# Loading and laying out the first queries and keys in two pieces, and waiting for the last stores on VectorE

### What is the reference?

```python
def _attn_ref(q, k, v):                      # q, k, v: (4, 8, 576, 64) f32
    scores = (1.0 / np.sqrt(64)) * np.matmul(q, k.transpose(0, 1, 3, 2))
    pos = np.arange(S)
    rel = pos[:, None] - pos[None, :]
    scores = np.where((rel >= 0) & (rel < 64), scores, -1000000000.0)
    attn = np.exp(scores - np.max(scores, axis=-1, keepdims=True))
    return np.matmul(attn / (np.sum(attn, axis=-1, keepdims=True) + 1e-09), v)

def _moe_ref(x, w_gate, w_val, w_out, rms_g):    # dense: 512 -> 1536 -> 512
    xn = x / np.sqrt(np.mean(x * x, axis=-1, keepdims=True) + 1e-06) * rms_g
    g = xn @ w_gate
    return g * (1.0 / (1.0 + np.exp(-g))) * (xn @ w_val) @ w_out

def _moe2_ref(x, w_gate, w1, w2):                # 8 experts, top 1
    expert_idx = np.argmax(x @ w_gate, axis=1)
    ...
    for e in range(8):
        xe = x[expert_idx == e]
        out[expert_idx == e] = gate_w * (np.maximum(xe @ w1[e], 0.0) @ w2[e])

# reference: attention, heads joined to x (2304, 512), then _moe_ref, then _moe2_ref
```

### What does the change do?

The loads of the first unit's queries and keys are cut into a piece with the first 192 columns (`FIRST`) and one with the other 384 (`REST`). The first pieces are issued by SyncE (queries) and ScalarE (keys), ahead of all else on their queues. VectorE lays out the first unit's queries, the first piece and then the rest, and makes `heads` by four memsets. The mask comes from three selections over all 128 partitions and 192 columns; VectorE copies each half of the partitions from its own columns. GpSimd rounds `ident` into `ident_r`. At the end VectorE waits for the last four scatters; GpSimd waits for none, and its nest of branches is ordered otherwise.

```diff
--- before.py
+++ after.py
@@ -96,6 +96,9 @@
 STRIP_PAIRS = 3, 5, 7
 
 
+FIRST, REST = slice(0, BPJ * WIN), slice(BPJ * WIN, S)
+
+
 
 
 
@@ -180,7 +183,7 @@
         vt = [r.take(f"vt{u}", NBLK - 1, P) for u in range(2)]
         mask = r.take("mask", 1 + BPJ, KEYS, dt=F32R)
         mask_at = r.at
-        mask_raw = r.take("mask_raw", 2, KEYS)
+        mask_raw = r.take("mask_raw", 2, WIN + KEYS)
         r = Region(mask_at)
         pr = [r.take(f"pr{u}", NBLK, KEYS) for u in range(2)]
         pt = r.take("pt", JOBS, BPJ * P)
@@ -270,6 +273,8 @@
         xT_out = [sem(f"xT_out{u}") for u in range(2)]
         xc_in, small_in, sq_step = sem("xc_in"), sem("small_in"), sem("sq_step")
         wrb_in = sem("wrb_in")
+        q_first, k_first, qbd_first = sem("q_first"), sem("k_first"), sem("qbd_first")
+        heads_set = sem("heads_set")
         gv_split, wo_split, xn_scaled, xn_rounded = sem("gv_split"), sem("wo_split"), sem("xn_scaled"), sem("xn_rounded")
         y_stored = sem("y_stored")
         part_in = [sem(f"part_in{i}") for i in range(PARTS)]
@@ -340,6 +345,9 @@
 
         @blk.sync
         def _(sp):
+            sp.dma_start(qraw[0][:, FIRST], qT[0][:, FIRST]).then_inc(q_first, 16)
+            sp.dma_start(qraw[0][:, REST], qT[0][:, REST]).then_inc(q_in[0], 16)
+            sp.dma_start(kt[0][:, REST], kT[0][:, REST]).then_inc(k_in[0], 16)
             for s_ in (y_stored, *xT_out):
                 sp.sem_inc(s_, 16)
 
@@ -373,8 +381,6 @@
                     sp.wait_ge(w_in[i], 16 * c + 16)
                     sp.dma_start(strip_of(GV_raw, c, i), w[c]).then_inc(w_in[i], 16)
 
-            load_q(0, 0)
-            load_k(0, 0)
             load_q(1, 1)
             load_k(1, 1)
             for u in range(2):
@@ -471,32 +477,28 @@
                 pool.wait_ge(blank, steps[0])
 
             g = nc.gpsimd
-            def select(t, wait=True, **what):
-
-                g.affine_select(out=t, in_=t, **what).then_inc(blank, 1)
-                steps[0] += 1
-                if wait:
-                    pool.wait_ge(blank, steps[0])
-
-            for t, x in ((heads, 1.0), (ident, 0.0), (mask_raw, 0.0)):
-                g.memset(t[:], x).then_inc(blank, 1)
+            def select(t, ready=None, **what):
+
+                ins = g.affine_select(out=t, in_=t, **what)
+                if ready is None:
+                    link(ins)
+                else:
+                    ins.then_inc(ready, 1)
+
+            for t in (mask_raw, ident):
+                g.memset(t[:], 0.0).then_inc(blank, 1)
                 steps[0] += 1
             pool.wait_ge(blank, steps[0])
 
-            select(heads[:, 0:1], wait=False, compare_op=ALU.is_ge, fill=0.0, base=HD - 1, pattern=[[0, 1]], channel_multiplier=-1)
-            select(heads[:, 1:2], wait=False, compare_op=ALU.is_ge, fill=0.0, base=-HD, pattern=[[0, 1]], channel_multiplier=1)
+
+            select(mask_raw[:, 0, :], consts, compare_op=ALU.is_ge, fill=MASKED, base=0, pattern=[[-1, WIN + KEYS]],
+                   channel_multiplier=1)
+            select(mask_raw[:, 1, :], compare_op=ALU.is_gt, fill=MASKED, base=0, pattern=[[1, WIN + KEYS]],
+                   channel_multiplier=-1)
+            select(mask_raw[:, 1, :], consts, compare_op=ALU.is_ge, fill=MASKED, base=WIN, pattern=[[-1, WIN + KEYS]],
+                   channel_multiplier=1)
             select(ident[:], compare_op=ALU.not_equal, fill=1.0, base=0, pattern=[[-1, P]], channel_multiplier=1)
-            halves = [slice(a * WIN, (a + 1) * WIN) for a in range(2)]
-            for half in halves:
-
-                select(mask_raw[half, 0, :], compare_op=ALU.is_ge, fill=MASKED, base=0, pattern=[[-1, KEYS]],
-                       channel_multiplier=1)
-
-                select(mask_raw[half, 1, :], compare_op=ALU.is_gt, fill=MASKED, base=0, pattern=[[1, KEYS]],
-                       channel_multiplier=-1)
-            for half in halves:
-                select(mask_raw[half, 1, :], compare_op=ALU.is_ge, fill=MASKED, base=WIN, pattern=[[-1, KEYS]],
-                       channel_multiplier=1)
+            g.tensor_scalar(ident_r[:], ident[:], 1.0, 1.0, ALU.mult, ALU.mult).then_inc(mask_ready, 1)
             g.memset(eps[:], 1e-6).then_inc(consts, 1)
 
 
@@ -550,7 +552,8 @@
                         g.tensor_tensor(ssq[:], ssq[:], sq[:], ALU.add).then_inc(sq_step, 1)
                         pool.wait_ge(sq_step, done((2 * KD - 1) * c + 2 * k + 1))
 
-            lay_out_q(0)
+            pool.wait_ge(heads_set, 4)
+            pool.wait_ge(qbd_ready, done(2))
             lay_out_q(1)
 
             link(g.memset(upper[:], 0.0))
@@ -638,8 +641,6 @@
             pool.wait_ge(ids_ready, 2)
             pool.wait_ge(eid_ready, 2)
             used = used_tiles(pool)
-            def stored(s):
-                pool.wait_ge(o_out[s % DEEP], 16 * (s // DEEP + 1))
 
             for s in range(LEAST):
                 ahead = s + DEEP - 1
@@ -652,22 +653,22 @@
 
             def last_rows(s):
 
-                with pool.If(used > s):
-                    if s + DEEP - 1 < SLOTS:
-                        with pool.If(used > s + DEEP - 1):
-                            gather(s + DEEP - 1)
+                if s + 1 < SLOTS:
+                    with pool.If(used > s + 1):
+                        if s + DEEP - 1 < SLOTS:
+                            with pool.If(used > s + DEEP - 1):
+                                gather(s + DEEP - 1)
+                        scatter(s)
+                        last_rows(s + 1)
+                with pool.If(used == s + 1):
                     scatter(s)
-                    if s + 1 < SLOTS:
-                        last_rows(s + 1)
-                    stored(s)
 
             last_rows(LEAST)
-            for s in range(LEAST - DEEP, LEAST):
-                stored(s)
 
 
         @blk.scalar
         def _(act):
+            act.dma_start(kt[0][:, FIRST], kT[0][:, FIRST]).then_inc(k_first, 16)
             for s_ in (exp_ready, o_copied, misc_read, sig_ready, ysb_ready, hi_ready, xsT_hi_ready, hrow_ready, h2T_hi_ready):
                 act.sem_inc(s_, LEAD)
             for s_ in w_in[0:2]:
@@ -882,8 +883,8 @@
                 nc.tensor.matmul(ps[:, MISC, 0:CH], ones_r[:].bitcast(F32), ssq[:], start=True, stop=True).then_inc(misc_ready, 1)
 
 
-            def scores(j, n, u, b, loads):
-                if b == 0:
+            def scores(j, n, u, b, loads, at=0):
+                if b == at:
                     pe.wait_ge(qbd_ready, done(2 * n + 2))
                     pe.wait_ge(k_in[u], loads)
                 pe.wait_ge(exp_ready, done(j - 2))
@@ -918,10 +919,12 @@
                                                 start=True, stop=True)
                 last.then_inc(o_ready, 1)
 
-            pe.wait_ge(consts, 1)
-            pe.wait_ge(mask_ready, 3)
+            pe.wait_ge(consts, 3)
+            pe.wait_ge(mask_ready, 5)
+            pe.wait_ge(qbd_first, 2)
+            pe.wait_ge(k_first, 16)
             for j, u, b in jobs(0, 2 * JOBS):
-                scores(j, u, u, b, 16)
+                scores(j, u, u, b, 16, 1 - u)
                 if j >= T_LAG:
                     weights_T(*job_before(j, j, T_LAG))
                 if j >= O_LAG:
@@ -1203,10 +1206,28 @@
                 dve.wait_ge(o_ready, done(j - 2))
                 nc.vector.tensor_copy(pt[:, b, :], ps[:, T_BANK + (JOBS * u + b) % 2, 0:BPJ * P]).then_inc(pt_copied, 1)
 
+            def lay_out_first(cols, ready):
+
+                for a in range(2):
+                    nc.vector.tensor_scalar(qbd[0][:, cols.start // WIN:cols.stop // WIN, a * WIN:(a + 1) * WIN],
+                                            qraw[0][:, cols].rearrange("p (i r) -> p i r", r=WIN),
+                                            heads[:, a:a + 1], SCALE, ALU.mult, ALU.mult).then_inc(ready, 1)
+
+            of_half = [(slice(a * WIN, (a + 1) * WIN), slice(a * WIN, a * WIN + KEYS)) for a in range(2)]
+            for a, (half, _) in enumerate(of_half):
+                for b in range(2):
+                    nc.vector.memset(heads[half, b:b + 1], float(a == b)).then_inc(heads_set, 1)
             dve.wait_ge(consts, 1)
-            nc.vector.tensor_copy(mask[:, 0, :], mask_raw[:, 0, :]).then_inc(mask_ready, 1)
-            nc.vector.tensor_copy(mask[:, 1:, :], mask_raw[:, 1:2, :].to_broadcast([P, BPJ, KEYS])).then_inc(mask_ready, 1)
-            nc.vector.tensor_copy(ident_r[:], ident[:]).then_inc(mask_ready, 1)
+            for half, cols in of_half:
+                nc.vector.tensor_copy(mask[half, 0, :], mask_raw[half, 0, cols]).then_inc(mask_ready, 1)
+            dve.wait_ge(heads_set, 4)
+            dve.wait_ge(q_first, 16)
+            lay_out_first(FIRST, qbd_first)
+            dve.wait_ge(consts, 2)
+            for half, cols in of_half:
+                nc.vector.tensor_copy(mask[half, 1:, :], mask_raw[half, 1:2, cols].to_broadcast([WIN, BPJ, KEYS])).then_inc(mask_ready, 1)
```

(5 more changed lines are left out.)

### What did one profiled run look like?

One profiled execution on the slowest core, in us unless ns is written; L12 is line 12 of the kernel. 1 busy time (PEld: TensorE's weight loads), 2 busy tenths in 40 slices (PEclk: granted clock), 3 DMA queues, 4 the chain that ended last, 5 costly groups with the idle time before them and its releaser, 6 DMA issues.

```text
span 848.4 us, 15267 instructions
## 1 busy us (share of the span) xinstructions
PE 822.3 (97%) x4803; PEld 734.6 (87%) x4804; DVE 486.9 (57%) x975; ACT 287.0 (34%) x664; POOL 223.4 (26%) x196
## 2 busy tenths in 40 slices
PE   6998999999999999999999999899999999999995
PEld 6887889999999999999999999798888888888884
DVE  5887832547664865676485758834324645564351
ACT  5766621221122131213213123325325435453430
POOL 5267799403001200300030003150831111110100
PEclk9999999999999999999999999899999999999999
DMA  6897880002002000200200012206264544655100
GB/s 203 251 318 251 302 326 37 1 8 68 1 1 75 1 1 4 75 0 1 75 1 1 1 38 100 99 25 236 80 218 150 188 170 148 242 181 190 53 18 20
DMA packets 38598, 88.22 MB, mean 104 GB/s; under 512 B 4030, under 2 KB 13246, under 8 KB 38016
## 3 DMA queue, kind: packets, MB, share of 16 engines
q1 hardware_dynamic: 33488, 72.89, 25.2%
q0 software_dynamic: 3360, 10.23, 3.4%
q10 hardware_dynamic: 1680, 4.21, 1.4%
HBM read 73.16 MB, written 14.94 MB: 104 GB/s over the span
## 4 chain that ended last, share of the span: by engine, by line
PE 90%; DVE 3%; DMA 2%; issue 1%; ACT 1%; POOL 1%; SPq 0%; POOLq 0%; DVEq 0%; ACTq 0%
PE ps L951 26%; PE ps L953 26%; PE ps L952 26%; PE ps L896 3%; DMA kt<-kT 2%; PE ps L1087 2%; DVE ps L1284 2%; PE ps L916 2%; PE ps L892 1%; PE ps L904 1%; PE ps L1007 1%; PE ps L1124 0%; ACT pr L684 0%; PE ps L882 0%; PE ps L1116 0%
## 5 line engine op out<-in xcount | busy, mean ns | idle before, releaser
L951 PE MATMUL ps<-xn_hi,GV_hi 128*128 128x384 f32 x576 | 196.3, 341 | 0.4 <-issue 0.3
L953 PE MATMUL ps<-xn_hi,GV_lo 128*128 128x384 f32 x576 | 193.9, 337 | 0.0
L952 PE MATMUL ps<-xn_lo,GV_hi 128*128 128x384 f32 x576 | 193.5, 336 | 0.0
L951 PEld LDWEIGHTS ps<-xn_hi,GV_hi 128*128 128x128 f32 x576 | 108.8, 189 | 4.3 <-issue 0.8
L952 PEld LDWEIGHTS ps<-xn_lo,GV_hi 128*128 128x128 f32 x576 | 108.7, 189 | 3.2
L953 PEld LDWEIGHTS ps<-xn_hi,GV_lo 128*128 128x128 f32 x576 | 108.5, 188 | 0.0
L1284 DVE CUSTOM_DVE_ANT_0 ps<-ysb,wrb 128x512 f32<-128x512 f32 x120 | 100.6, 838 | 5.0
L739 ACT ACTIVATE h_hi<-ps 128x384 fp32r<-128x384 f32 x72 | 35.4, 491 | 174.1 <-DVE ps L1254 174.1
L733 ACT ACTIVATE sig<-ps 128x384 f32<-128x384 f32 x72 | 35.4, 492 | 165.6 <-PE ps L953 165.5
L951 PE MATMUL ps<-Wo_hi,h_hi 128*128 128x512 f32 x216 | 84.6, 392 | 2.5 <-DVE h_lo L1257 2.3
L1249 DVE TENSOR_TENSOR silu<-sig,ps 128x384 f32<-128x384 f32 x72 | 39.8, 552 | 81.8 <-ACT sig L733 81.3
(11 more groups left out here) (162 smaller groups left out, 1401.4 us busy)
## 6 DMA issues: line engine op xcount, KB each, us to landing
EW_raw<-w SPq DMA_DIRECT2D x32, 1024.0 KB, 7.1
vt<-vW SPq DMA_DIRECT2D x32, 192.0 KB, 4.6
qraw<-qT SPq DMA_DIRECT2D x16, 288.0 KB, 3.7
kt<-kT SPq DMA_DIRECT2D x16, 288.0 KB, 4.3
xT_rows<-xo SPq DMA_DIRECT2D x16, 288.0 KB, 3.8
y_rows<-ysb SPq DMA_DIRECT2D x6, 768.0 KB, 4.0
xraw<-xT_rows SPq DMA_DIRECT2D x5, 768.0 KB, 5.6
vt<-vW SPq DMA_DIRECT2D x16, 128.0 KB, 4.1
```

Of the source, the lines that this page charges most:

```text
L951: nc.tensor.matmul(out, a_hi, b_hi, start=start, stop=False)
L952: nc.tensor.matmul(out, a_hi, b_lo, start=False, stop=False)
L953: return nc.tensor.matmul(out, a_lo, b_hi, start=False, stop=stop)
```

### How long did it take before?

| | |
|---|---|
| time, median of 3 runs | 853.27 us (850.57 to 854.55) |
| the profiled execution's own time | 850.78 us |
| its span | 848.4 us |
| granted TensorE clock, mean | 0.992 |
| PE busy | 822.3 us (97% of the span) |
| DVE busy | 486.9 us (57%) |
| ACT busy | 287.0 us (34%) |
| POOL busy | 223.4 us (26%) |
| DMA | 88.22 MB, mean 104 GB/s |

### Faster or slower?

The edit saved 0.57% of the run time.

The changed kernel took 847.74 us (median of 4 runs, 847.12 to 849.27), the kernel before in the same comparison 853.07 us (4 runs, 850.57 to 854.55): a ratio of 0.9943, interval 0.9916 to 0.9970. That is 5.3 us less by the medians.

The account below looks back on a forecast made before the run. The prediction took the whole kernel as bound by TensorE, busy 97% of the span. From 853.3 us it took 1.0 for the earlier start and 1.0 for the tail, giving 851.3 us, 8 times in 10 between 848.8 and 854.0.

Parts of the forecast that it names:

- the tail: After the last scatter's landing: about 4.5 us follow it, and 1 us is gained as GpSimd's branches pass before the scatter.
- the level: Base of the sum: the kernel before at 853.3 us, from which 1.0 and 1.0 us were taken.
- The term for the start: At the head: TensorE starts near 5.4 us and not at 6.63, 1.2 us earlier, of which 1.0 us is kept.
- The order of releasers: At the head: VectorE releases TensorE last, after two layouts of about 0.3 us each and two mask copies, 1.1 us.
- Loss in transfers: In attention: where transfers queue, some of the start's 1.2 us may be lost, so 1.0 us is kept.
- GpSimd's branches passed earlier: At the tail: GpSimd's branches now pass before the last scatter; part of the estimated 1 us gain.
- the way to a slower end: At the tail: VectorE's branches end it 1.5 us later than GpSimd did; with start's gain lost, 854.5 us; slower by over 0.5%: 0.05.

Follow-up runs that it names:

- the head's part alone: The changed kernel with the old tail put back (GpSimd waits for the last scatters, old order of branches): 848.71 us, ratio 1.0000 to the kernel before.
- the tail's part alone: The kernel before with only the tail changed (VectorE waits for the last four scatters, new order of branches): 848.98 us, ratio 0.9993.

### Why was the prediction wrong in its time and nearly right in its cause?

The prediction took 1 us for an earlier start and 1 us for the tail off 853.3 us, and gave 851.3 us with a range of 848.8 to 854.0. The measured time was 847.74 us, below the range.

**The main cause of the measured outcome.** The changed kernel ran at its usual level, and the number that the sum started from was not the usual level of the kernel before. In three later comparisons on three chips, 90 runs of the kernel before have a mean of 850.44 us (846.71 to 856.5), and 32 runs of the changed kernel a mean of 847.61 (843.18 to 853.35): the change gives 2.8 us, with a standard error of 0.4. The 847.74 us of the first comparison is where those 32 runs are; its 853.07 us for the kernel before is 2.6 us above the 90. The interval of that comparison (0.9916 to 0.9970) just holds 0.9967, which 2.8 us would be.

**The step that failed: the level.** The sum started at 853.3 us, the median of three runs. Timed again, the same kernel's median was 850.3 us over 90 runs. From 850.3 the same forecast of minus 2 us gives 848.3, and the changed kernel's median in those comparisons was 847.3. The page offered a warning that was not used: the profiled execution took 850.78 us, near the low end of the three timed ones, which were 4 us apart. A range of 2.5 us to either side was too narrow around a base known no better than that. Why the first runs of the kernel before were high stays open. Of all ways to pick four of the 90 runs, under 1 in 100 have a median of 853.07 us or more, and of three runs 1 in 50 one of 853.27 or more. So it was rare luck, or that chip at that time ran the kernel before more slowly. The trace of before is of another execution than these (850.78 us), and no run here tells the two apart.

**The term for the start was too small.** The forecast was TensorE 1.2 us earlier, with 1.0 kept. It started 1.55 us earlier (5.08 us against 6.63). The order of releasers was as forecast: two layouts on VectorE, then two mask copies. What was mis-sized was when they could begin: the layout ran at 3.21 us, not near 3.5, and the three selections took 1.13 us, not 1.65. The two layouts took 0.73 us where 0.6 had been put, the two copies 1.12 where 1.1 had. With the mask alone changed the first matmul came at 5.71 us, so 0.92 us of the gain are the selections' and 0.63 the split load's and the layout's. With VectorE's layout but whole loads it came at 6.42 us, as VectorE stood 1.39 us for the queries.

**Loss in transfers: not shown, and the visible wait was not one.** The forecast kept 1.0 of 1.2 us because transfers queue in attention. The trace seemed to prove more than that: with the early start ScalarE waited 1.5 us for a store, and the dense stage, which follows attention, began only 0.53 us earlier than before (103.52 against 104.05 us). But with ScalarE's 2 MB of weight loads issued ahead of that store, the wait was gone and the time the same (0.9968 against 0.9965 of the kernel before). And with the start put off by 10.4 us, by forty memsets on GpSimd ahead of its first layout, the kernel took 1.0122 of its time, 10.4 us more. A start put off by 5.2 us in the same way cost 3.6 us (2.0 to 5.0), which alone would have misled. By the spans the two delays together passed nine tenths of the shift, so a loss of a tenth or two of 1.55 us is not excluded. The stretch from the first matmul to the first of the dense stage points the same way: in five traces with a late start (6.6 us or later) it was 97.4, 100.5, 96.5, 97.0 and 96.8 us, mean 97.6, and in seven with the early start and its loads in place 98.4, 98.6, 95.2, 97.5, 97.2, 98.0 and 99.5, mean 97.8. Single traces differ by up to 5 us there for reasons that have nothing to do with the change, so the two means, 0.2 us apart, are known to about 0.9 us only.

**The tail: size right, reason half right.** The forecast was 1 us from the scatter's landing on, with GpSimd's branches passed earlier as one reason. From the last scatter's issue to the end the kernel before needed 7.14 us and the changed one 6.03. With VectorE waiting and GpSimd's branches in their old order it was 5.94, with GpSimd waiting and the branches in the new order 6.78. So GpSimd as the one that waits costs about 1.2 us in the old order, and the branches matter only while it does. What GpSimd does in that time no record shows; that it wakes or leaves more slowly stays open. VectorE's own branches, named as the way to a slower end, cost nothing visible.

**The sum put right.** 1.55 us from the start, passed nearly whole, and 1.1 to 1.2 from the tail are 2.7 us; 2.8 us were measured, 2.0 to 3.6 at two standard errors. With the head's part alone the time fell by 1.1 us and with the tail's part alone by 0.9, by the means, with standard errors of 0.6 and 0.7. Both are smaller than the traces say, but within their errors.

**What makes executions differ.** Among the 90 runs of the kernel before the time goes with the mean granted TensorE clock (correlation -0.79): the 15 with a clock of 0.995 or more have a median of 848.05 us, the 10 with 0.989 or less 853.89. The windows of the first trace of before show one place where it is lost (stretch, its length, busy us and count of PE, PEld, DVE, ACT and POOL, granted clock, DMA share, GB/s):

```profile
82.00:84.00 2.00, 1.84 (x23) 1.66 (x22) 1.97 (x3) 1.31 (x8) 1.34 (x2) 1.00 0.38 143
84.00:86.00 2.00, 0.12 (x2) 0.00 (x0) 2.00 (x4) 0.47 (x3) 0.83 (x1) 1.00 0.89 233
86.00:88.00 2.00, 1.99 (x21) 1.92 (x22) 1.93 (x6) 1.77 (x10) 1.80 (x4) 0.79 0.74 234
88.00:90.00 2.00, 2.00 (x17) 1.55 (x16) 1.82 (x5) 1.76 (x10) 0.49 (x1) 0.50 0.50 159
90.00:92.00 2.00, 2.00 (x23) 1.77 (x22) 0.95 (x3) 0.48 (x3) 0.82 (x2) 0.86 0.43 150
92.00:94.00 2.00, 2.00 (x24) 1.76 (x24) 1.81 (x6) 1.51 (x10) 1.90 (x3) 1.00 0.86 221
```

After TensorE stood still for 1.9 us, waiting for VectorE, its granted clock falls to 0.50 and is back after 92. Another execution of the same kernel had the same pause and no fall there, but two others, after waits for keys of 2.3 us (near 58 us) and 2.15 us. Around the second:

```profile
96.00:98.00 2.00, 0.82 (x15) 0.51 (x13) 1.67 (x4) 1.50 (x8) 1.83 (x3) 1.00 1.06 395
98.00:100.00 2.00, 1.04 (x8) 1.04 (x9) 0.00 (x0) 0.00 (x0) 1.83 (x4) 0.99 0.82 255
100.00:102.00 2.00, 2.00 (x18) 1.55 (x17) 1.76 (x4) 1.30 (x7) 1.92 (x3) 0.50 1.05 393
102.00:104.00 2.00, 2.00 (x18) 1.83 (x18) 0.55 (x2) 0.07 (x1) 2.00 (x2) 0.65 0.79 262
104.00:106.00 2.00, 2.00 (x32) 1.76 (x28) 1.75 (x6) 1.41 (x8) 1.92 (x2) 1.00 0.81 228
```

That execution's span was 851.1 us against 848.4. Not every fall follows a pause. Sixteen traces were taken, two of the kernel before, four of the changed one and ten of variants, and in six of the variants' the clock falls between 578 and 583 us while TensorE is busy without a gap; just before, it runs 24 matmuls of 8 columns each, as it also does in the traces without this fall. The stretch from 560 to 600 us, first in the kernel before, then with the tail alone changed:

```profile
560.00:600.00 40.00, 40.00 (x236) 35.48 (x235) 19.12 (x62) 17.25 (x25) 12.63 (x6) 1.00 0.42 145
560.00:600.00 40.00, 40.00 (x227) 35.08 (x226) 18.36 (x60) 16.68 (x24) 11.03 (x6) 0.96 0.41 141
```

A level of 0.50 is 1.2 GHz, 1.00 is 2.4 GHz (0.79 or 0.65 are slices that hold a change). The Trainium skill's page "TensorE: Matmul & The Clock Gate", Part 1, names the same two levels, and the rows agree. The page also says that the point of the change to the higher one varies from run to run; what varies in these traces is whether a fall comes at all after the same work. Up to the last scatter the sixteen traces spent between 3 and 14 us at the lower level. If half of that time is lost, an estimate from half the clock, the spans without it are 843.3 and 844.3 us in the two traces of the kernel before and 842.0, 842.6, 840.5 and 840.1 in the four of the changed one: 2.5 us apart on average, close to the 2.8 of the timings, and with less spread than the spans as they are. That chance of this kind makes the spread stays a reading of these numbers; no run here forced the clock, and of the first comparison's four runs of the kernel before no clock is on record.

### What carries over to other kernels?

Before a change of 2 us is judged in a kernel whose executions spread over 8 us, time the kernel before often enough to know its level: here a median of three lay 2.8 us above the mean of 90. A new wait beside a smaller gain than expected is a candidate and not yet its cause. Taking the wait away, and putting the start off by more than the spread of the runs, decided it here. Where one engine's constants gate the first matmul, count the instructions on it and split the load so that the work moved elsewhere can begin; and see whether another engine than GpSimd can wait for the last landings: VectorE did so here with 1.1 us less at the end.

### What did the runs show of the hardware that was not expected?

- The engine that waits last shapes the end: in the traces told here, 7.1 to 7.2 us passed from the last scatter's issue to the end when GpSimd waits (old order of branches), and 5.9 to 6.1 us when VectorE does.
- A VectorE copy of 64 partitions costs what one of 128 does: two of 64x384 took 1.12 us, 0.56 each, where one of 128x384 had taken 0.54. The Trainium skill's page "VectorE: DVE Perf Modes", section "Why `tensor_reduce` can't reduce along partition axis", says that the engine streams along the free dimension with one pipeline per partition; the trace agrees. GpSimd's selection behaves likewise: 0.41 us for 64x128 in the row of six, and for 128x192 in the rows of three 0.38 us in the changed kernel and 0.44 us with the mask alone changed.
- With queries and keys whole and both issued at 0.74 us, the layout could begin only at 4.55 us; with the first third of each ahead it began at 3.21. With the queries whole at 1.00 us and the keys behind them at 1.45, it began at 4.03: issued later, the queries were there earlier.
- TensorE's granted clock fell to 0.50 near 580 us in six traces of sixteen while it had no gap in its work.
